# Attention of paired heads ahead of two MLPs: pairs transposed by the host, the first 18 pairs in plain float32, later scores stacked on 128 rows

**Trace summary.** One profiled execution on the slowest core, in us unless ns is written; L12 is line 12 of the kernel. 1 busy time (PEld: TensorE's weight loads), 2 busy tenths in 40 slices (PEclk: granted clock), 3 DMA queues, 4 the chain that ended last, 5 costly groups with the idle time before them and its releaser, 6 DMA issues.

```text
span 666.6 us, 9696 instructions
## 1 busy us (share of the span) xinstructions
PE 636.8 (96%) x3128; PEld 518.4 (78%) x3128; DVE 439.9 (66%) x1012; ACT 366.4 (55%) x793; POOL 481.1 (72%) x646
## 2 busy tenths in 40 slices
PE   3777999999999999999999999999999999999996
PEld 2666778888788888887888888888888888888885
DVE  4888555555565555554322229988888888888885
ACT  2677444444465455443322227766676666776664
POOL 3898986778777777776776677777766677777652
PEclk9999999999999999999999999999999999999999
DMA  6536841120202020000333330000010000000001
GB/s 142 128 95 153 258 142 34 32 64 0 64 1 64 0 64 1 1 1 5 115 103 93 99 96 0 1 0 1 1 63 2 0 1 1 33 31 1 0 2 63
DMA packets 71865, 32.68 MB, mean 49 GB/s; under 512 B 49792, under 2 KB 66176, under 8 KB 71808
## 3 DMA queue, kind: packets, MB, share of 16 engines
q1 hardware_dynamic: 71808, 32.00, 17.2%
HBM read 28.84 MB, written 3.15 MB: 48 GB/s over the span
## 4 chain that ended last, share of the span: by engine, by line
PE 87%; POOL 7%; DVE 2%; issue 2%; ACT 1%; DMA 1%; DVEq 0%; SPq 0%; POOLq 0%
PE ps L546 39%; PE ps L515 39%; PE ps L460 3%; POOL arena L374 2%; PE ps L470 2%; POOL v_lo L339 2%; PE ps L481 1%; PE ps L482 1%; PE ps L483 1%; POOL v_hi L337 1%; POOL kq L382 1%; POOL arena L388 1%; DMA counts<-in_n_local_dram 1%; PE ps L446 0%; PE ps L447 0%
## 5 line engine op out<-in xcount | busy, mean ns | idle before, releaser
L515 PE MATMUL ps<-xT_hi,wi_hi 128*128 128x512 f32 x384 | 152.8, 398 | 1.2 <-issue 0.9
L515 PE MATMUL ps<-xT_hi,wi_lo 128*128 128x512 f32 x384 | 150.2, 391 | 0.0
L515 PE MATMUL ps<-xT_lo,wi_hi 128*128 128x512 f32 x384 | 149.7, 390 | 0.0
L355 POOL TENSOR_TENSOR wi_lo<-w_raw,wi_hi 128x512 fp32r<-128x512 f32 x96 | 124.4, 1296 | 8.0
L365 POOL TENSOR_TENSOR wo_lo<-w_raw,wo_hi 128x512 fp32r<-128x512 f32 x96 | 124.2, 1294 | 8.0
L350 POOL TENSOR_SCALAR wi_hi<-w_raw 128x512 fp32r<-128x512 f32 x96 | 59.3, 618 | 51.4 <-PE ps L515 51.4
L363 POOL TENSOR_SCALAR wo_hi<-w_raw 128x512 fp32r<-128x512 f32 x96 | 59.8, 623 | 46.4 <-PE ps L546 46.4
L928 DVE TENSOR_TENSOR g_lo<-ps,g_hi 128x512 fp32r<-128x512 f32 x96 | 65.9, 687 | 32.9 <-ACT g_hi L730 32.6
L730 ACT ACTIVATE g_hi<-ps 128x512 fp32r<-128x512 f32 x96 | 57.8, 602 | 51.9 <-DVE ps L922 44.1
L515 PEld LDWEIGHTS ps<-xT_hi,wi_hi 128*128 128x128 f32 x384 | 72.2, 188 | 14.8 <-issue 1.6
L515 PEld LDWEIGHTS ps<-xT_lo,wi_hi 128*128 128x128 f32 x384 | 72.2, 188 | 14.3
(11 more groups left out here) (77 smaller groups left out, 1213.2 us busy)
## 6 DMA issues: line engine op xcount, KB each, us to landing
w_raw<-in_moe_w_in_dram SPq DMA_DIRECT2D x32, 256.0 KB, 3.1
w_raw<-in_moe_w_out_dram SPq DMA_DIRECT2D x32, 256.0 KB, 3.7
arena<-in_q_dram SPq DMA_DIRECT2D x12, 256.0 KB, 2.9
arena<-in_k_dram SPq DMA_DIRECT2D x12, 256.0 KB, 3.6
arena<-in_v_dram SPq DMA_DIRECT2D x12, 256.0 KB, 3.7
out_dram<-arena SPq DMA_DIRECT2D x12, 256.0 KB, 2.1
arena<-in_v_dram SPq DMA_DIRECT2D x10, 192.0 KB, 3.1
arena<-in_v_dram SPq DMA_DIRECT2D x10, 64.0 KB, 1.9
```

The costliest lines, as they stand in the source:

```text
L355: pool.tensor_tensor(wi_lo[:, n % 2], w_raw[:, n % NF, 0:512], wi_hi[:, n % 2].bitcast(F32), ALU.subtract).then_inc(wi_lo_done, 1)
L515: mm = pe.matmul(dst, ws[:, n % 2, w], xs[:, kd, tok], start=i == 0, stop=i == 3 * KD - 1)
```

**Starting point.**

| what | value |
|---|---|
| time, median of 3 runs (lowest to highest) | 666.65 us (666.40 to 666.93) |
| span of the profiled execution | 666.6 us |
| busy: PE, PEld | 636.8, 518.4 us |
| busy: DVE, ACT, POOL | 439.9, 366.4, 481.1 us |
| PE busy in 0 to 10, 10 to 60, 60 to 80, 80 to 640 us of the span | 1.1, 36.9, 18.5, 558.8 us |
| chain that ended last | PE 87%, POOL 7%, DVE 2% |
| mean of one L730 `g_hi` copy by ACT, 128x512 from PSUM (x96) | 602 ns |
| mean of one L928 `g_lo` by DVE, 128x512 (x96) | 687 ns |
| granted TensorE clock, all slices | 1.0 of full speed |

**Computes.**

```python
scores = scale * np.matmul(q, k.transpose(0, 1, 3, 2)) + bias        # (2, 8, 768, 768)
scores = np.where(is_global | is_local, scores, -1e9)
a = np.exp(scores - np.max(scores, axis=-1, keepdims=True))
x = np.matmul(a / (np.sum(a, axis=-1, keepdims=True) + 1e-09), v)    # -> (1536, 512)
h = x @ w_in1                       # 512 -> 2048
x = np.maximum(0.01 * h, h) @ w_out1
h = x @ w_in2
P = a0 + a1 * h + a2 * h**2 + a3 * h**3
Q = 1.0 + abs(b0) * abs(h) + abs(b1) * h**2
return (P / (Q + 1e-06)) @ w_out2   # (1536, 512)
```

**Patch.** The host lays queries and keys out as (batch, pair, 128 rows of two heads by 64, tokens) and values as (batch, pair, tokens, 128), so the transpositions of queries and keys go. The first 18 pairs multiply scores and values in plain float32, one multiply for three, without splits of their factors; scores, transposed probabilities and outputs have two PSUM banks each, and the probabilities a ring of four. Their result is copied by ACT and split by POOL. For the later 30 pairs a DMA brings queries and keys twice, on rows 0 to 63 and 64 to 127. One ACT copy of 768 columns gives both high parts, DVE turns the second half of the queries into low parts and makes the low keys; a score is then two multiplies on 128 rows in place of three on 64. POOL no longer moves keys. The flag is computed by POOL, the mask by DVE ahead of the branch, and the tables of the other tiles by ACT.

```diff
-    def bank_set(j):
-
-        return 2 * (j % 4) if j < AHEAD else 6
-
-    def before(j):
-
-        return (None if j < 4 else j - 4) if j < AHEAD else j - 1
+    def s_bank(j):
+
+        return 2 * (j % 2) if j < AHEAD else 6
+
+    def p_bank(j):
+
+        return 4 + j % 2 if j < AHEAD else 7
+
+    def o_bank(j):
+
+        return 6 + j % 2 if j < AHEAD else 7
...
-        kq = sb("kq", [P, KD, 2, 3, P], F32R)
+        kq_hi = sb("kq_hi", [P, 3 * W], F32R)
+        k_lo = sb("k_lo", [P, 2 * W], F32R)
...
-        prob = cut(8192, 2, 2, W)
-        h_act = cut(9216, 2, 512)
+        prob = cut(8192, PRING, 2, W)
+        h_act = cut(10240, 2, 512)
+        pt_all = cut(11264, 2, 512)
+        x_all = cut(12288, 2, P)
+        kq_in = cut(3072 + 3 * KD * P, 2, 3 * W)
 
...
+            def load_twice(j):
+
+                i, hp = divmod(j, KD)
+                b_, t = tile_of(i)
+                if j == AHEAD:
+                    sp.wait_ge(s_ready, 2 * FIRST)
+                if j >= AHEAD + 2:
+                    sp.wait_ge(kq_lo_done, 2 * (j - AHEAD - 1))
+                keys = kq_in[:, j % 2, 0:2 * W].rearrange("p (h c) -> p h c", h=2)
+                queries = kq_in[:, j % 2, 2 * W:].rearrange("p (h c) -> p h c", h=2)
+                k2, q2 = (x[b_, hp].rearrange("(h d) s -> d h s", h=2) for x in (k, q))
+                for copy in range(2):
+                    rows = slice(copy * D, (copy + 1) * D)
+                    sp.dma_start(queries[rows], q2[:, :, P * t:P * t + P]).then_inc(kq_in_s[j % 2], 16)
+                    for c0, k0, n in key_window(t):
+                        sp.dma_start(keys[rows, :, c0:c0 + n], k2[:, :, k0:k0 + n]).then_inc(kq_in_s[j % 2], 16)
...
-            def move_keys(j):
-
-                if j < PAIRS and not half0(j):
-                    hp = j % KD
-                    c = slice(0 if tile_of(j // KD)[1] == 1 else NGLOB, P)
-                    pool.wait_ge(s_ready, 2 * (j - KD) + 2)
-                    pool.tensor_scalar(kq[:, hp, :, 0, c], kq[:, hp, :, 1, c].bitcast(F32), 1.0, 1.0,
-                                       ALU.mult, ALU.mult).then_inc(k_moved, 1)
...
+            def split_early_x(j):
+
+                i, hp = divmod(j, KD)
+                hi = xT_hi[:, hp, i * P:(i + 1) * P]
+                pool.wait_ge(x_copied, 2 * j + 2)
+                pool.tensor_scalar(hi, x_all[:, j % 2], 1.0, 1.0, ALU.mult, ALU.mult).then_inc(early_x_hi, 1)
+                pool.wait_ge(early_x_hi, j + 1)
+                pool.tensor_tensor(xT_lo[:, hp, i * P:(i + 1) * P], x_all[:, j % 2], hi.bitcast(F32), ALU.subtract
+                                   ).then_inc(early_x_done, 1)
...
-                    move_keys(j + KD)
-                    if j == 2:
-                        pool.wait_ge(setup, OTHER_TILES_DONE)
-                    if 2 <= j < 2 + KD:
-                        make_tables(j - 2, 1)
-
-                    if j == 7:
+                    make_first_tables(hp)
+                for s in range(AHEAD + 4):
+                    if s < AHEAD:
+                        scale_p(s)
+                    if s >= 4:
+                        split_early_x(s - 4)
+                    if s == 9:
                         high_w_in(0)
-                    if j == 9:
+                    if s == 11:
                         low_w_in(0)
...
+            def early_scores(j):
 
                 i, hp = divmod(j, KD)
-                bank = ps[:, bank_set(j)]
+                c = half0(j)
                 pe.wait_ge(qk_in[i % 2], 16 * fills(i)[0])
-                if before(j) is not None:
-                    pe.wait_ge(max_done, 2 * before(j) + 2)
-                cols = slice(hp * P, (hp + 1) * P)
-                pe.transpose(bank[:, 0:P], k_in[:, i % 2, cols], ident[:])
-                pe.transpose(bank[:, P:2 * P], q_in[:, i % 2, cols], ident[:]).then_inc(qkT_ready, 1)
-
-            def scores(j):
-
-                pe.wait_ge(qk_lo_done, j + 1)
-                hp, c = j % KD, half0(j)
+                if j >= 2:
+                    pe.wait_ge(max_done, 2 * (j - 1))
                 for h in range(2):
                     r = slice(h * D, (h + 1) * D)
-                    if h == 1 and before(j) is not None:
-                        pe.wait_ge(x_lo_done, 2 * before(j) + 2)
-                    dst = ps[:, bank_set(j) + h, c * P:W]
-                    for i, (q_part, k_part) in enumerate(((0, 0), (0, 1), (1, 0))):
-                        keys = kq[r, hp, k_part, c:2].rearrange("p a b -> p (a b)")
-                        mm = pe.matmul(dst, kq[r, hp, q_part, 2], keys, start=i == 0, stop=i == 2)
-                    mm.then_inc(s_ready, 1)
+                    pe.matmul(ps[:, s_bank(j) + h, c * P:W], q_in[r, i % 2, hp], k_in[r, i % 2, hp, c * P:],
+                              start=True, stop=True).then_inc(s_ready, 1)
+
+            def scores(j):
+
+                c = half0(j)
+                pe.wait_ge(kq_lo_done, 2 * (j - AHEAD + 1))
+                for h in range(2):
+                    if j == AHEAD and h == 0:
+                        pe.wait_ge(early_x_done, AHEAD)
+                    elif j > AHEAD and h == 0:
+                        pe.wait_ge(max_done, 2 * j)
+                    elif j > AHEAD:
+                        pe.wait_ge(x_lo_done, 2 * (j - AHEAD))
+                    dst = ps[:, s_bank(j) + h, c * P:W]
+                    queries = kq_hi[:, 2 * W + h * P:2 * W + (h + 1) * P]
+                    keys = slice(h * W + c * P, (h + 1) * W)
+                    pe.matmul(dst, queries, kq_hi[:, keys], start=True, stop=False)
+                    pe.matmul(dst, queries, k_lo[:, keys], start=False, stop=True).then_inc(s_ready, 1)
...
+            def early_values(j):
+
+                i, hp = divmod(j, KD)
+                pe.wait_ge(v_in_s[i % 2], 16 * fills(i)[1])
+                pe.wait_ge(pt_copied, j + 1)
+                if j >= 2:
+                    pe.wait_ge(x_copied, 2 * (j - 1))
+                dst = ps[:, o_bank(j), 0:2 * P]
+                for half in range(half0(j), 2):
+                    mm = pe.matmul(dst, v_in[:, i % 2, half, hp * P:(hp + 1) * P],
+                                   pt_all[:, j % 2, 2 * half * P:2 * (half + 1) * P],
+                                   start=half == half0(j), stop=half == 1)
+                mm.then_inc(o_ready, 1)
...
             with pe.If(fast > 0):
                 for s in range(AHEAD + 3):
                     if s < AHEAD:
-                        transpose_qk(s)
-                    if 0 <= s - 1 < AHEAD:
-                        scores(s - 1)
-
-                    if s == AHEAD + 1:
+                        early_scores(s)
+                    if s == AHEAD + 2:
                         product_in(0, 0, SPLIT)
                     if 0 <= s - 2 < AHEAD:
                         transpose_p(s - 2)
                     if 0 <= s - 3 < AHEAD - 1:
-                        weighted_values(s - 3)
+                        early_values(s - 3)
+                early_values(AHEAD - 1)
                 product_in(0, SPLIT)
-                weighted_values(AHEAD - 1)
...
-            def split_qk(j):
-                act.wait_ge(qkT_ready, j + 1)
-                if not half0(j):
-                    act.wait_ge(k_moved, moves(j))
-                elif j >= KD:
-                    act.wait_ge(s_ready, 2 * (j - KD) + 2)
-                act.activation(kq[:, j % KD, 0, 1:3].rearrange("p a b -> p (a b)"), ps[:, bank_set(j), 0:2 * P],
-                               ACT.Copy).then_inc(qk_hi_done, 1)
...
+            def high_kq(j):
+                act.wait_ge(kq_in_s[j % 2], 16 * twice_fills(j))
+                if j > AHEAD:
+                    act.wait_ge(s_ready, 2 * j)
+                act.activation(kq_hi[:], kq_in[:, j % 2], ACT.Copy).then_inc(kq_hi_done, 1)
+
+            def copy_early_x(j):
+                act.wait_ge(o_ready, j + 1)
+                if j >= 2:
+                    act.wait_ge(early_x_done, j - 1)
+                for h in range(2):
+                    r = slice(h * D, (h + 1) * D)
+                    act.activation(x_all[r, j % 2], ps[r, o_bank(j), h * P:(h + 1) * P], ACT.Copy
+                                   ).then_inc(x_copied, 1)
...
             def step(n, attend):
                 j = FIRST + n
                 if attend and AHEAD <= j < PAIRS:
-                    split_qk(j)
+                    high_kq(j)
                 if attend and AHEAD < j <= PAIRS:
                     split_p(j - 1)
...
-                for s in range(AHEAD + 4):
+                for s in range(AHEAD + 3):
                     if s < AHEAD:
-                        split_qk(s)
-                    if 0 <= s - 4:
-                        split_x(s - 4)
-                    if 0 <= s - 1 < AHEAD:
-                        exps(s - 1)
-                    if 0 <= s - 2 < AHEAD:
-                        split_p(s - 2)
+                        exps(s)
+                    if s == 2:
```

(216 more changed lines are left out.)

97 lines of the change are left out of this document (35 added, 62 removed).

**Effect.** New time over old: 1.0385, so slower.

The changed kernel takes 694.71 us (median of 4 runs, 689.49 to 695.10) against 666.79 us for the kernel before (median of 4). The ratio on record is 1.0385, 95% interval 1.0346 to 1.0423; the two medians alone give 1.042. The kernel is slower by some 28 us; the prediction was 674 us, in a range of 656 to 684.

The account below looks back on a forecast made before the run. GpSimd was taken to pace the early pairs, a closing loop of waits between engines the later steps: 666.65 - 7 (first stage) + 15 (26 full steps at about 0.6 us), about 674 us, 8 times in 10 between 656 and 684.

Parts of the forecast that it names:

- The direction and the mechanism: Later steps: a nearly closed loop of waits between engines closes, making the kernel slower; slower was given 0.75.
- the price of the split: Later steps, VectorE: splits of 512 and 256 columns instead of 256 add 0.69 us, with 0.41 us staying.
- The first stage: Early pairs, paced by GpSimd: last early pair about 11 us forward, about 4 us given back, so minus 7.
- The rival: Later steps: loop stays open, TensorE stays the bound, 13 us more saved, about 646 us; faster was given 0.20.

**Why the prediction was wrong.**

**The main cause.** In each later step VectorE's results feed TensorE, and TensorE's product feeds the next results: scores, maximum, exponential, high and low hidden values, then the low part of the probabilities (`pt_lo`), the weighted values, the rest of the product, the next scores. Each engine takes its queue in program order, so an operation that stands in that queue ahead of `pt_lo` is part of this loop even if its own result is needed only later. The copy and the split of queries and keys stand there in both kernels, and the change made them longer: the copy on ScalarE from 0.38 to 0.84 us, the split on VectorE from one of 0.41 us to two of 1.10 and 0.72. TensorE then waited 37.2 us for `pt_lo`, and the step rose from 7.83 to 8.93 us. With nothing changed but their place, behind `pt_lo`, the kernel took 670.6 us in place of 694.7; with only the copy done twice and the split three times in the old kernel, that one took 695.5 in place of 669.1 us.

**The direction and the mechanism were right.** The prediction said that TensorE's waiting was within 0.1 us of beginning, that the loop of waits would close, and that the kernel would be slower. The lengthened old kernel puts that slack at 0.13 us.

**The step that failed is the price of the split.** The prediction let `pt_lo` end 0.8 us later, with 0.69 us added on VectorE; that price was taken from a split of 512 columns that reads one operand from PSUM, for new ones that read both from SBUF beside a busy GpSimd. Less 0.1 us of slack and 0.1 us for earlier scores, this gave 0.6 us per step and 15 us in all (26 times 0.6 is nearer 16). Measured from the start of `g_lo`, the low hidden values, which stand ahead of all three in VectorE's queue, `pt_lo` ends 1.53 us later (3.31 us against 1.78). The two splits take 1.10 and 0.72 us, 0.7 us more than the 0.69 and 0.42 that the same two take beside an idle GpSimd. With GpSimd's splits cut to a few columns `pt_lo` ended 0.82 us later, the step was 8.21 us and the kernel took 675.1 us, 19.6 less (19 by the ratios to the old kernel). So of the 1.10 us by which a step grew, 0.38 are the longer operations at the plain price and 0.72 the collision with GpSimd. Over all steps, from the first `pt_lo` to the last, that is 10.5 and 18.2 us of 28.7.

A second, smaller error went the other way: the way from `pt_lo` to the next `g_lo` became 0.3 us shorter (5.61 us, against 5.92 in the lengthened old kernel, whose loop is closed too), where 0.1 was forecast. So at the plain price a step grows by 0.38 us and not by 0.6, and that 675.1 us lies so close to the 674 predicted is in part luck: the steps then cost 10.5 us in place of 15, and their start cost 2.7 us that no term had.

The trace of the changed kernel held the sign in one place: the one step in which GpSimd had next to nothing to do meanwhile, at the end of a block, has the split of the keys (`k_lo`) at 0.73 and that of the queries (`kq_hi`) at 0.42 us. The Trainium skill (SBUF — State Buffer, "Who interferes with whom" and "SBUF: two separate sides") states that a VectorE instruction with two SBUF inputs contends with a GpSimd instruction that reads SBUF, and that the one that starts second is blocked for the whole of the first. The trace agrees to within 0.15 us: `k_lo` begins at 223.18 and ends at 224.28, so 0.69 us of plain work would begin at 223.59, and GpSimd's `wi_lo`, a split of the MLP's weights, ends at 223.73 by its record. Its next, `wo_hi`, begun at 223.71, in turn takes 1.05 in place of 0.62 us. Splits that read PSUM, `g_lo` and `pt_lo`, kept 0.69 us beside the same GpSimd work.

**The first stage: right in size.** Forecast were 11 us forward for the last scaling and 4 given back, because the splits of the last results stand ahead of the second weight tile in GpSimd's queue: minus 7. Measured are 12.9 forward, 4.7 given back, minus 8.2 (7.1 to 7.2 in the three other kernels with this first stage). The order in the queue is not all of the 4.7: GpSimd also stood idle 2.2 us there, waiting for ScalarE's copy of the last result. The pairs follow one another after 2.32 us (21.97 to 52.11 for 13), estimated 2.35. Which engine sets that pace is not shown: in this stretch TensorE was busy for 86%, GpSimd for 77% and VectorE for 72%.

**The rival was half true.** The rival that the prediction named had TensorE as the bound, 13 us saved in the steps (30 steps at its 0.49 us each are nearer 15), and 646 us. With the copy and the split behind `pt_lo` and GpSimd's splits cut to a few columns the steps took 13.3 us less than before (211.4 us from the first `pt_lo` to the last, against 224.7), and a step was 7.28 us, TensorE's own work. The saving was there all the time, under the waits. The kernel took 651.6 us; the start of its steps cost 3.3 us more than before, which the rival did not have. It leaves out most of GpSimd's splits, so it shows the bound and is no kernel to use.

**What the prediction left out.** From the start of the second slice's product (`product_in(1)`) to the first `pt_lo` the changed kernel took 15.8 us, the old one 11.3; no term of the prediction has these 4.6 us. TensorE stood idle 2.6 us ahead of that product and 2.2 us ahead of the first scores of the steps, for which the first split of queries and keys was late. At the end of the first pause and 0.5 us behind the second it fell to half its clock. The windows of 1 us of the changed kernel (us, PE, PEld, DVE, ACT, POOL busy, granted clock, DMA share, GB/s):

```profile
62.00:63.00 1.00, 1.00 (x4) 0.81 (x3) 0.00 (x0) 0.00 (x0) 1.00 (x1) 0.50 0.43 125
63.00:64.00 1.00, 1.00 (x3) 0.72 (x3) 0.00 (x0) 0.00 (x0) 0.92 (x3) 0.50 0.01 3
64.00:65.00 1.00, 1.00 (x5) 0.85 (x4) 0.00 (x0) 0.00 (x0) 1.00 (x1) 0.84 0.00 0
...
73.00:74.00 1.00, 1.00 (x4) 0.81 (x3) 0.79 (x3) 0.14 (x1) 0.99 (x3) 0.50 0.46 120
```

Twelve multiplies took 4.44 us there (61.28 on) and 2.7 to 2.8 elsewhere. Two such stretches and the wait of 2.2 us are some 5 us. The falls were not in every execution: the three runs of the changed kernel with a mean granted clock of 0.99 took 694.6 to 695.1 us, and the one at 1.00 took 689.5 us, still above the 684 us at the top of the predicted range. The balance of the two profiles is minus 8.2 us in the first stage, plus 4.6 at the start of the steps, plus 28.7 in them and plus 1.2 behind: 26.2 us.

**What to carry to other kernels.**

An engine's queue in program order makes every instruction between two links of a loop a link itself. Before putting longer work into such a queue, measure how much of the step the loop leaves free (here by lengthening an operation in it), and place work that is needed late behind the result that another engine waits for. Price a VectorE operation by a row with its operands in the same memories and the same neighbour on GpSimd: two operands in SBUF beside a busy GpSimd cost 1.10 and up to 1.40 us here, not 0.69 and 0.42.

**What the runs showed of the hardware.**

- VectorE and GpSimd take turns, rather than sharing, where VectorE reads two SBUF operands: the split of 64x256 took 0.42 us alone, 0.72 behind the end of one GpSimd operation and 1.40 behind most of another, which itself rose from 1.30 to 1.73 us.
- TensorE fell to the lower of its two clocks (granted 0.50, 1.2 of 2.4 GHz) at the end of a pause of 2.6 us and behind one of 2.2 us, for 3.4 us each (60.9 to 64.3 and 71.2 to 74.6). In the steps it waited for `pt_lo` 27 times, 1.4 us on average and 1.9 at most, and fell only once, at 190.6, 1.2 us behind the end of the longest wait. A pause alone does not decide it: in both kernels with GpSimd's splits cut to 4 columns the same pause of 2.6 us brought no fall.
- A plain float32 multiply of 128x256 took 0.43 us (two, shown as four records, 0.86 us), a float32r one 0.12.
